# Fused delta-rule attention and mixture of experts: v's scale found in two phases, x_sorted zeroed in smaller steps, all first weight splits inside the attention, and one scale factor a slot

### What is the reference?

```python
B, H, S, D = 4, 8, 768, 48             # attention, delta rule
k_n = k / (norm(k) + 1e-6)
for t in range(S):
    y[:, :, t] = q[:, :, t] @ state                      # before the update
    v_old = state^T @ k_n[:, :, t]
    state += beta[:, :, t] * outer(k_n[:, :, t], v[:, :, t] - v_old)
x = y as (3072 tokens, 384)
logits = x @ w_gate + modality_bias[modality_id]         # 8 experts, top 1
e = argmax(logits); gate = softmax(logits)[e]
x = gate * (relu(x @ w1[e]) @ w2[e])                     # F = 1024
h = max(x @ m1, x @ m2, x @ m3, 0)                       # F = 768
out = h @ m_out
```

### Which lines change?

v's squares are read by chunk (786 KB, 6 pieces) instead of in four pieces of all v. The scale of the first two chunks comes from those two chunks; the scale of the rest comes from all six, which are read during the first attention slots, and at chunk 2 each state is multiplied once by the ratio. Zeroing is issued in 8 pieces over SyncE's slots 4 to 21 instead of 8 together with weight loads, each after the one before has landed, and a scatter waits for as many pieces as it needs. The weight loads come two slots later in SyncE's order. All 16 pieces of the first quarter are split in the attention. The expert factor of each slot is gathered once a quarter into `sback`, so `add` loads no register, and the expert numbers of `copy_w1` are kept in registers.

```diff
@@ -409,8 +415,8 @@
...
-        SPLIT = {NT - 9 + i: [i] for i in range(9)}
-        REST = range(9, NP)
+        SPLIT = {NT - 1 - NP + i: [i] for i in range(NP)}
+        ZEROED, ZEROS = (4, 5, 6, 9, 12, 15, 18, 21), [0, 4, 8] + SY[1:]
...
@@ -465,28 +471,29 @@
...
-            "PE": [("L", -5), ("KK", 2), ("D60", -3), ("U", -4), ("B", -3), ("P61", -3), ("Y1", -4), ("D61", -3), ("S", -4),
+            "PE": [("L", -5), ("v sums", -6), ("KK", 2), ("D60", -3), ("U", -4), ("B", -3), ("P61", -3), ("Y1", -4), ("D61", -3), ("S", -4),
...
-                    ("p41", -2), ("split", -4), ("N1", 2), ("root", 5), ("v", -1), ("Y", -4), ("p50", -2), ("cum", -4)],
+                    ("p41", -2), ("split", -4), ("N1", 2), ("root", 5), ("v", -1), ("Y", -4), ("v squares", 0), ("all v", 1), ("p50", -2), ("cum", -4)],
...
-                    ("K1", 2), ("U", -4), ("scale rows", -5), ("B", -3), ("S", -4), ("sum", 6), ("M40", -2), ("M41", -2),
+                    ("K1", 2), ("U", -4), ("scale rows", -5), ("v sums", -5), ("v scales", -6), ("B", -3), ("S", -4),
+                    ("rescale", -1), ("sum", 6), ("M40", -2), ("M41", -2),
...
-            "SP": [("inv in", -5), ("w", 1), ("block out", -1), ("inv out", -4), ("k", 4), ("block in", -1)],
+            "SP": [("inv in", -5), ("z", 1), ("w", -1), ("block out", -1), ("inv out", -4), ("k", 4), ("block in", -1)],
...
-                   ("Tk", 4), ("KK", 4), ("Tk", 5), ("KK", 5), ("v sums", 0)],
+                   ("Tk", 4), ("KK", 4), ("Tk", 5), ("KK", 5), ("P40", 0), ("P41", 0), ("v sums", 0)],
...
-                    ("all v", 0), ("N0", 1), ("N1", 1), ("square", 5), ("Tk", 3), ("root", 5), ("N0", 2), ("N1", 2), ("square", 6),
-                    ("Tk", 4), ("N0", 3), ("N1", 3), ("N0", 4), ("N1", 4), ("root", 6), ("Tk", 5),
-                    ("v squares", 0), ("v squares", 1), ("v squares", 2), ("v squares", 3)],
+                    ("N0", 1), ("N1", 1), ("all v", 0), ("square", 5), ("Tk", 3), ("root", 5), ("N0", 2), ("N1", 2),
+                    ("all v", 1), ("square", 6), ("Tk", 4), ("N0", 3), ("N1", 3), ("v squares", 0), ("v squares", 1),
+                    ("N0", 4), ("N1", 4), ("root", 6), ("Tk", 5)],
...
@@ -731,20 +738,27 @@
...
                 if what == "w":
-                    if t == 4:
-                        sp.wait_ge(vss_ok, VP)
+                    if t == 4 + 2 * E - 4:
+                        sp.wait_ge(vss_ok, NC)
...
-                    if 6 <= t < 14:
-                        a, z = NSLOT * (t - 6) // 8, NSLOT * (t - 5) // 8
-                        sp.dma_start(x_sorted[a * P:z * P, :].rearrange("(s p) d -> p s d", p=P),
-                                     zrow.unsqueeze(1).to_broadcast([P, z - a, DM])).then_inc(zero_in, 16)
+                if what == "z" and t in ZEROED:
+                    n = ZEROED.index(t)
+                    need(sp, zero_in, 16 * n)
+                    a, z = ZEROS[n], ZEROS[n + 1]
+                    sp.dma_start(x_sorted[a * P:z * P, :].rearrange("(s p) d -> p s d", p=P),
+                                 zrow.unsqueeze(1).to_broadcast([P, z - a, DM])).then_inc(zero_in, 16)
+            expert_of = {}
...
-                e = sp.value_load(eid[0:1, n % NSLOT:n % NSLOT + 1], min_val=0, max_val=E - 1)
+                if n % NSLOT not in expert_of:
+                    expert_of[n % NSLOT] = sp.value_load(eid[0:1, n % NSLOT:n % NSLOT + 1], min_val=0, max_val=E - 1)
+                e = expert_of[n % NSLOT]
...
@@ -821,7 +835,7 @@
...
-                pool.wait_ge(zero_in, 16 * 8)
+                pool.wait_ge(zero_in, 16 * (c + 3))
...
@@ -876,14 +890,14 @@
...
-                if what == "all v":
-                    flat = v.rearrange("b h s d -> (b h s d)").rearrange("(p n w) -> p n w", p=P, n=VP)
-                    for n in range(VP):
-                        act.dma_start(vall[:, n, :], flat[:, n, :]).then_inc(vall_in, 16)
-                if what == "v squares":
-                    act.wait_ge(vall_in, 16 * VP)
-                    nc.scalar.activation(vall[:, t, :], vall[:, t, :], ACT.Square, accum_out=vss[:, t:t + 1]).then_inc(vss_ok, 1)
+                if what == "all v" and t < NC:
+                    need(act, vss_ok, t - 1)
+                    act.dma_start(vall[:, t % 2, :], v.rearrange("b h s d -> (b h) s d")[:, t * P:(t + 1) * P, :].rearrange(
+                        "g (j s) d -> g j (s d)", j=P // B // H)).then_inc(vall_in[t % 2], 16)
+                if what == "v squares" and t < NC:
+                    act.wait_ge(vall_in[t % 2], 16 * (t // 2 + 1))
+                    nc.scalar.activation(vall[:, t % 2, :], vall[:, t % 2, :], ACT.Square, accum_out=vss[:, t:t + 1]).then_inc(vss_ok, 1)
                 if what == "v":
...
@@ -931,7 +945,7 @@
...
-                                         scale=vback[:, t % B:t % B + 1]).then_inc(y_ok, 1)
+                                         scale=vback[:, t // (FIRST_SCALED * B) and 1, t % B:t % B + 1]).then_inc(y_ok, 1)
                 if what == "X":
...
@@ -965,9 +979,6 @@
...
-            for i in REST:
-                split_high(0, i)
...
@@ -1204,31 +1215,39 @@
...
-                if what == "v sums":
-                    dve.wait_ge(vss_ok, VP)
+                if what == "v sums" and t < 2:
+                    seen = (FIRST_SCALED, NC)[t]
+                    dve.wait_ge(vss_ok, seen)
...
-                    nc.vector.tensor_reduce(vsum, vss, axis=AX.X, op=ALU.add).then_inc(vscale_ok, 1)
-                    dve.wait_ge(vscale_ok, 1)
+                    nc.vector.tensor_reduce(vsum, vss[:, 0:seen], axis=AX.X, op=ALU.add).then_inc(vscale_ok, 1)
+                    dve.wait_ge(vscale_ok, 5 * t + 1)
...
-                if what == "v scales":
-                    dve.wait_ge(vss_mm, 1)
+                if what == "v scales" and t < 2:
+                    dve.wait_ge(vss_mm, t + 1)
...
-                    dve.wait_ge(vscale_ok, 3)
-                    nc.vector.tensor_scalar(vscale.bitcast(i32), vhalf, float(-(1 << 23)), float(202 << 23), ALU.mult, ALU.add).then_inc(vscale_ok, 1)
-                    nc.vector.tensor_scalar(vback.bitcast(i32), vhalf, float(1 << 23), float(52 << 23), ALU.mult, ALU.add).then_inc(vscale_ok, 1)
-                    dve.wait_ge(vscale_ok, 5)
+                    dve.wait_ge(vscale_ok, 5 * t + 3)
+                    nc.vector.tensor_scalar(vscale[:, t].bitcast(i32), vhalf, float(-(1 << 23)), float(202 << 23), ALU.mult, ALU.add).then_inc(vscale_ok, 1)
+                    nc.vector.tensor_scalar(vback[:, t].bitcast(i32), vhalf, float(1 << 23), float(52 << 23), ALU.mult, ALU.add).then_inc(vscale_ok, 1)
+                    dve.wait_ge(vscale_ok, 5 * t + 5)
+                    if t == 1:
+                        nc.vector.tensor_tensor(vratio, vscale[:, 1], vback[:, 0], ALU.mult).then_inc(vscale_ok, 1)
+                if what == "rescale" and t // B == FIRST_SCALED:
+                    dve.wait_ge(vscale_ok, 11)
+                    dve.wait_ge(s_ok, t + 1 - B)
+                    nc.vector.tensor_scalar(sblk[:, t % B], sblk[:, t % B], vratio[:, t % B:t % B + 1], None, ALU.mult).then_inc(rescaled, 1)
                 if what == "B":
...
-                    nc.vector.scalar_tensor_tensor(rest[:, :, :], vraw[:, t % 3], vscale[:, t % B:t % B + 1],
+                    nc.vector.scalar_tensor_tensor(rest[:, :, :], vraw[:, t % 3], vscale[:, t // (FIRST_SCALED * B) and 1, t % B:t % B + 1],
...
-                    nc.vector.scalar_tensor_tensor(left[:, :, :], vraw[:, t % 3], vscale[:, t % B:t % B + 1],
+                    nc.vector.scalar_tensor_tensor(left[:, :, :], vraw[:, t % 3], vscale[:, t // (FIRST_SCALED * B) and 1, t % B:t % B + 1],
...
@@ -1327,11 +1346,15 @@
...
+            expert_of = {}
...
-                e = dve.value_load(eid[0:1, n % NSLOT:n % NSLOT + 1], min_val=0, max_val=E - 1)
+                if n % NSLOT not in expert_of:
+                    expert_of[n % NSLOT] = dve.value_load(eid[0:1, n % NSLOT:n % NSLOT + 1], min_val=0, max_val=E - 1)
+                e = expert_of[n % NSLOT]
...
@@ -1339,14 +1362,22 @@
...
-                e = dve.value_load(eid[0:1, s:s + 1], min_val=0, max_val=E - 1)
...
-                back = wback[qq % 2][:, bass.ds(e, 1)]
+                dve.wait_ge(gate_ok, 6 + 2 * qq)
+                back = sback[:, qq % 2, s:s + 1]
...
+            def slot_backs(qq):
+                dve.wait_ge(gate_ok, 4 + 2 * qq)
+                dve.wait_ge(wscale_ok, 16 * (qq + 1))
+                nc.vector.tensor_tensor(slot_back, slot_is, wback[qq % 2].unsqueeze(1).to_broadcast([P, NSLOT, E]), ALU.mult).then_inc(gate_ok, 1)
+                dve.wait_ge(gate_ok, 5 + 2 * qq)
+                nc.vector.tensor_reduce(sback[:, qq % 2, :], slot_back, axis=AX.X, op=ALU.add).then_inc(gate_ok, 1)
...
@@ -1403,13 +1434,14 @@
...
-            for i in REST:
-                split_low(0, i)
...
```

(43 more changed lines are left out.)

### Where does the old version spend its time?

The page is one execution under the profiler, slowest core; times in us unless marked ns, Lnnn a source line. Parts: engine busy times, 40 slices in busy tenths (PEclk is TensorE's granted clock), DMA queues, the critical chain, the costliest instruction groups (busy, mean ns, idle before and its releaser), DMA issues.

```text
span 970.2 us, 27405 instructions
## 1 busy us (share of the span) xinstructions
PE 861.1 (89%) x9700; PEld 626.3 (65%) x9700; DVE 640.0 (66%) x1592; ACT 479.8 (49%) x1064; POOL 266.5 (27%) x652
## 2 busy tenths in 40 slices
PE   3348999899898993699999999999999999999998
PEld 2237888888887883587877767767454545454544
DVE  5857888879888877789879889768524242424232
ACT  3254676676676664478367376346423232323212
POOL 2445567878888734000000000010110101010000
PEclk9558999999999997799999999999999999999999
DMA  9889898877665521785276384785110101010000
GB/s 190 249 150 291 182 217 178 186 153 145 126 124 104 116 63 57 246 296 194 93 227 234 111 264 172 190 284 222 50 55 11 57 9 57 8 57 8 24 9 33
DMA packets 260269, 132.01 MB, mean 136 GB/s; under 512 B 183056, under 2 KB 248080, under 8 KB 259632
## 3 DMA queue, kind: packets, MB, share of 16 engines
q1 hardware_dynamic: 181264, 73.12, 28.9%
q10 hardware_dynamic: 75808, 47.79, 17.6%
q0 software_dynamic: 3072, 9.44, 3.2%
HBM read 74.35 MB, written 31.59 MB: 109 GB/s over the span
## 4 chain that ended last, share of the span: by engine, by line
PE 47%; DVE 17%; DMA 10%; issue 8%; POOL 8%; SPq 3%; DVEq 3%; ACT 3%; ACTq 0%; POOLq 0%
PE psum L1770 22%; PE psum L1789 7%; PE psum L1705 4%; PE psum L1718 4%; DVE arena L1256 3%; DMA inverses<-arena 3%; DVE arena L1337 2%; DMA arena<-arena 2%; DVE arena L1186 2%; DVE arena L1349 2%; DMA arena<-inverses 2%; POOL arena L573 2%; POOL arena L576 2%; PE psum L1509 1%; DVE arena L1327 1%
## 5 line engine op out<-in xcount | busy, mean ns | idle before, releaser
L1770 PE MATMUL psum<-arena 128*128 128x512 f16 x972 | 212.4, 379 | 0.4 <-DVE arena L1400 0.4
L1770 PEld LDWEIGHTS psum<-arena 128*128 128x128 f16 x972 | 95.1, 98 | 112.4 <-DVE arena L1400 0.8
L1705 PE MATMUL psum<-arena 128*128 128x128 f16 x2232 | 146.8, 220 | 12.1 <-DVE arena L1337 3.8
L1705 PEld LDWEIGHTS psum<-arena 128*128 128x128 f16 x2232 | 133.1, 99 | 32.4 <-issue 10.7
L841 POOL DMA_INDIRECT arena<-y_sorted,arena x24 | 22.8, 949 | 458.0 <-DMA y_sorted<-arena 253.1
L1718 PE MATMUL psum<-arena 128*128 x744 | 141.8, 327 | 3.4 <-DVE arena L1327 3.0
L1448 DVE SCALAR_TENSOR_TENSOR arena<-psum,arena 128x512 f32<-128x512 f32 x36 | 27.0, 751 | 141.7 <-PE psum L1770 141.7
L1718 PEld LDWEIGHTS psum<-arena 128*128 128x128 f16 x744 | 68.5, 98 | 36.7 <-issue 5.8
L1045 ACT ACTIVATE arena<-psum 128x256 f16<-128x256 f32 x124 | 47.3, 381 | 89.8 <-PE psum L1705 87.8
L1256 DVE SCALAR_TENSOR_TENSOR arena<-arena 128x384 f16<-128x384 f32 x128 | 74.8, 625 | 5.6 <-ACT arena L865 3.5
L916 ACT ACTIVATE arena<-psum 128x256 f16<-128x256 f32 x144 | 52.5, 382 | 44.0 <-PE psum L1536 43.5
(11 more groups left out here) (251 smaller groups left out, 1686.5 us busy)
## 6 DMA issues: line engine op xcount, KB each, us to landing
arena<-arena SPq DMA_DIRECT2D x62, 384.0 KB, 3.4
arena<-in_moe_w_dram ACTq DMA_DIRECT2D x57, 384.0 KB, 3.9
arena<-inverses SPq DMA_DIRECT2D x24, 512.0 KB, 5.4
keys_of<-arena SPq DMA_DIRECT2D x48, 128.0 KB, 3.5
arena<-in_moe_w_dram SPq DMA_DIRECT2D x16, 384.0 KB, 6.4
y_sorted<-arena ACTq DMA_DIRECT2D x31, 192.0 KB, 4.0
x_sorted<-arena SPq DMA_DIRECT2D x7, 768.0 KB, 7.8
arena<-in_k_dram SPq DMA_DIRECT2D x24, 192.0 KB, 4.7
```

The source lines that it names most:

```text
L1705: last = nc.tensor.matmul(psum[:, n % 2, fc * P:fc * P + P], w1[:, at:at + P], xT16[:, s, y, kc * P:kc * P + P], start=(i == 0), stop=(i = ...
L1770: last = nc.tensor.matmul(psum[:, 2 + 3 * (f % 2) + m, :], up_weight(w, m, kc, f), x16[:, par, kc, x, :], start=(i == 0), stop=(i == len(t ...
```

### How fast was the old version?

| what | value |
|---|---|
| measured, median of 3 | 971.11 us (967.76 to 973.03) |
| profiled execution, its time / its span | 971.98 us / 970.2 us, mean granted clock 0.956 |
| busy: PE, DVE, ACT, POOL | 861.1, 640.0, 479.8, 266.5 us |
| 0 to 60 us: PE busy, DMA share | 18.20 us, 0.91 |
| 60 to 80 us: PE busy, DMA share, clock | 15.60 us, 0.84, 0.55 |
| 200 to 300 us: PE, DVE busy, DMA share | 91.30 us, 83.57 us, 0.68 |
| 300 to 400 us: PE, DVE busy, clock | 73.62 us, 76.12 us, 0.88 |
| 500 to 600 us: PE, DVE busy | 94.87 us, 86.34 us |
| fetch of all v: 4 issues of 1152 KB, each to landing | 10.2 us |
| 0 to 100 us, median from issue to landing: load of k, fetch of inverses (ddt) | 5.0 us, 6.6 us |
| first and last U product (L1592) of the 24 tiles | 80.8 and 369.0 us |
| hidden products L1705, output products L1718: idle before them | 12.1 us, 3.4 us |

### Faster or slower?

New time over old: 1.0078, so slower.

The changed kernel takes 979.09 us (median of 7 runs, 976.06 to 981.91) against 971.77 us before (7 runs): ratio 1.0078, 95% interval 1.0051 to 1.0105. It is slower by 7.3 us, where 954 us was forecast. The profiled execution took 977.3 us, its span is 975.5 us, its mean granted clock 0.949.

A forecast was written before the change was run, and what follows sets the result against it. TensorE was taken to bound the middle of the attention and the expert quarters, with gains only where it waits: 971 - 4 - 5 - 4 - 3 + 2 - 3 = 954 us, range 941 to 966.

The forecast's parts named there:

- The gain ahead of the first tile: Before the first tile: about 4 us off the wait for v's sums and 5 us more from less DMA traffic.
- 4 for v's sums: At the start: the first P product waits behind v's sums; with a third of v read, about 4 us go.
- 5 for DMA engines set free: From 0 to 60 us: 3.1 MB less of v through DMA engines 0.91 busy, 5 us off before the first inverses.
- Smaller, sparser zeroing should free most of those 7 us: First tiles: a k load took 12.13 us against a median of 5.0; less late v reads and squares, 4 us gained.
- +2 us for the splits: Attention slots with VectorE 84% busy: seven more splits of 1.15 us, mostly in gaps, cost about 2 us.
- The hand-over: From attention to experts: without the split chain at its end, the first hidden product starts 3 us earlier.
- The experts: Expert quarters: fewer register loads before additions and copies; of 15.5 us TensorE idles before products, perhaps 3 go.
- The sentence on the other side: Attention tiles: late v pieces, ScalarE squares and added splits stretch each by 0.8 us over 24 tiles, giving 976 us.
- the terms for the first tiles: First tiles: freed k load wait of 7 us, set against 3.1 MB of late v and its squares, counted as 4 us gained.

### Why was the prediction wrong?

**Main cause.** The slot factors gain about 6 us, and the rest of the change costs about 14, nearly all of it in the attention's tiles. Built up from parts, the kernel takes 971.2 us before, 965.2 with the slot factors and kept registers alone, 971.8 with v's scale in two phases besides, 975.3 with seven more splits in the attention, and 979.1 with SyncE's new order of zeroing and weights. The largest step, 6.6 us, is the two-phase scale, the part that was to win; it is clear of noise. The others are 3.5 and 3.8 us by these medians, and 2.0 and 4.4 us when each kernel is taken against the kernel before as measured beside it. One median's interval is about 0.3%, 3 us, wide on either side, so the two last steps are each at the edge of what can be told, and the splits taken out of the full change moved nothing (979.4 us).

**The gain ahead of the first tile came, and was lost one tile later.** The forecast took 9 us off ahead of the first tile: 4 for v's sums, 5 for DMA engines set free. TensorE's first products with the fetched inverses did start 9.4 us earlier (52.0 against 61.5), and the first tile 5.2 us earlier: ScalarE stood 6.4 us for VectorE in between. The failed step was to carry that to the end. Before the change a load of k behind zeroing and weights already ended a wait at the second tile; when it goes out is set by SyncE's list, not by v's scale. With the two-phase scale and SyncE's old order the engines reached that wait earlier and stood there longer: ScalarE 10.2 us in place of the 5.3 with the slot factors alone, and the second tile came 1.2 us later than without the two phases.

**"Smaller, sparser zeroing should free most of those 7 us": the step that failed outright.** The pieces are as large as before (768 KB, one of 576), the first three follow each other in SyncE's list, and each waits for the last to land. SyncE stood there for 13.5 us (69.4 to 82.9), the k load went out at 84.6 in place of 73.2, ScalarE waited 14.9 us and TensorE 14.2. The term was -4 us; the second tile went from 5.2 us ahead to 4.5 behind, so it was +9.7. With that one k load issued ahead of the zeroing, the second tile came at 77.5 us and not 90.6, and the kernel took 973.8 us, 5.3 less: of the 13.1 us at the second tile 3.0 were left at the last, for SyncE then stood 18.6 us and the next k load halted the third tile (9.4 us). With the three pieces in one transfer, so without SyncE's wait, the wait for k was 9.0 us and the kernel took 976.3.

**The tiles behind.** The forecast had +2 us for the splits and nothing more. The trace after the change loses 10.7 us between the second tile and the last. Seen in it: TensorE's first products after the halt ran at half clock (90 to 95 us: 0.50; the 32 output products of the tile took 1.98 us, before 1.15). The forecast counted 1.15 us for each of seven more splits, mostly in gaps; five of the 16 in the attention took 2.6 to 2.7 us, where GpSimd works without a gap beside them, and before the change one of nine did. Behind each of the five TensorE waits 1.4 to 1.5 us, and from 200 to 330 us its granted clock was 0.93, where it was 1.00 before. With nine splits in place of 16 one such wait was left, the clock there was 0.99, and the last tile came 3.5 us earlier. ScalarE waited 2.9 and 5.6 us for a scatter to land, before 0.6 and 1.4; with SyncE's old order the first of these was 4.7, the second 1.6 again, and the kernel took 975.3 us. The late reads of v, left out, gave 3.3 us (975.8).

Of the 6.6 us that the two phases cost on top of the slot factors, their traces show 1.2 us at the second tile, 2.2 more by the ninth, and 3.6 between the ninth and the tenth, of which 2.5 are given back by tile 12 and lost again behind it (7.0 at the last; the first tile is tile 0). In the 3.6 us step a VectorE instruction of 0.17 us took 1.52 beside GpSimd, TensorE then waited 1.6 us for VectorE, and the granted clock fell to 0.72 for 5 us. Why the engines meet there with the two phases and not without them stays open, and so does the rest: the state is multiplied at tiles 8 to 11 (0.49 to 1.48 us each on VectorE), and neither that nor the late reads and squares were taken out of this kernel by themselves.

**The hand-over was right.** -3 us were forecast, as the split chain would no longer end the wait; from the last tile to the first hidden product it is 32.5 us in place of 34.9, so -2.4: the 2.55 us that TensorE had waited for VectorE just ahead of that product are gone, and only the fetch of the sorted rows is waited for. With nine splits it was 34.6 us again.

**The experts were priced somewhat low.** -3 us were forecast. Put alone into the kernel before, the slot factors and kept registers took it from 971.2 to 965.2 us, with 3.3 to 8.5 us as the interval of that gain. In the trace of that kernel 3.7 us of it lie behind the first hidden product and 1.2 ahead of it, and TensorE's idle time ahead of its products there is 13.2 us in place of 15.5. In the full change the idle time is 9.2 us (2.55 us of the fall is the wait for the splits, which goes by the hand-over) and the stretch from the first hidden product to the end is 7.5 us shorter, 6.5 with the two-phase scale and the slot factors alone. What the other parts add there was not told apart.

**The sentence on the other side** named the late v pieces, the squares and the splits, and 976 us. Its sum does not come out: 0.8 us over 24 tiles is 19 us, which on 954 gives 973. That 976 lay near the measured 979.1 is in part luck: it left out SyncE's waits and took the reads for more than they cost. Slower had been given a chance of 0.03, though the terms for the first tiles rested on nothing but the size of one wait.

The Trainium skill, SBUF — State Buffer, section "SBUF: two separate sides", says that a VectorE instruction with two SBUF inputs and a GpSimd instruction that reads SBUF share one port pair, held for a whole instruction. By that rule, the trace agrees at the long splits: they read two SBUF operands, the first half of the one at 298.78 us takes 2.15 us in place of 0.61, and it ends 0.43 us after GpSimd's scatter and its instruction of 1.17 us, which follow each other without a gap (298.34 to 300.50). Beside GpSimd's short instructions (0.2 to 0.6 us, as at 219.96 us) the two halves took their usual 1.14 us. No run moved the GpSimd work away from a split.

### What carries over to other kernels?

A wait for a landing in a queue that also issues loads is a wait for every engine those loads feed: look at what stands behind it in that queue's list, and at which slot the list has reached by then. Time won ahead of a wait that something else ends is not won; compare the place of every tile, not only the first. Measure each part of a bundle alone: here about 6 us of gain were hidden under about 14 us of cost.

### What did the runs show of the hardware?

- A halt has a second price. From 80 to 90 us no product ran on TensorE; it restarted at 0.50 granted clock (the 1.2 GHz level) for about 5 us (90 to 95 us), then 0.94 and 1.00 in the next two stretches of 5 us. Short waits can have it too: after three of the five waits of 1.4 to 1.5 us between 200 and 320 us the next 16 key products took 2.08 us in place of 1.16. The Trainium skill, TensorE: Matmul & The Clock Gate, section "What's actually happening", says that idleness throttles and activity releases; the stretch from 80 to 105 us agrees (0.50, 0.50, 0.50, 0.94, 1.00).
- The same VectorE instruction took 0.6 us or 2.1 us by what GpSimd did at the time (minimum 604, maximum 2149 ns in the changed kernel).
- A 192 KB scatter landed 2.7 us after its issue before the change and 7.0 us after it, where 1.1 MB of other transfers had been issued in the 2.2 us ahead of it. This is one pair of events; with the weight loads back in their place ScalarE's wait for that scatter was 4.4 us, with the zeroing back as well 1.6.
- Gains of 3.7, 4.3 and 13.1 us at the second tile (zeroing in one piece, late v not read, k load ahead) left 2.4, 1.6 and 3.0 us at the last: the tiles between are paced by other waits. Which, was not settled; GpSimd is 82% and VectorE 89% busy from 200 to 300 us after the change.
